# Attention and two MLPs on one core: the first swapped keys go ahead of the first values on SyncE

## The chip, the cores and the metric

One core of a Trainium2 chip. Its engines are TensorE (matrix products, writes to PSUM), VectorE, ScalarE, GpSimd and SyncE; SyncE does no arithmetic here, it only issues transfers, which 16 DMA engines carry out. Each engine works through its own list of instructions in order, and they meet at semaphores. The metric is the time of one execution on the device in microseconds (us); the smaller is the better.

## The reference

The kernel computes an attention over q, k and v with rotary embedding, and then two MLP blocks on its output. All inputs and outputs are fp32. Batch 4, 8 heads, 576 positions, head size 64, model width 512.

```python
def _attn_ref(q, k, v):                      # (4, 8, 576, 64) each
    def rotate(x):
        x1, x2 = (x[..., :half], x[..., half:])
        return np.concatenate([x1 * cos - x2 * sin, x1 * sin + x2 * cos], axis=-1)
    q_rot, k_rot = (rotate(q), rotate(k))
    scores = 1.0 / np.sqrt(D) * np.matmul(q_rot, k_rot.transpose(0, 1, 3, 2))
    attn = np.exp(scores - np.max(scores, axis=-1, keepdims=True))
    attn = attn / (np.sum(attn, axis=-1, keepdims=True) + 1e-09)
    return np.matmul(attn, v)

def _moe_ref(x, g_ln, w_ch1, w_ch2):         # x: (4, 576, 512), w_ch1: (512, 2048)
    xn = (x - mu) / np.sqrt(var + 1e-06) * g_ln
    return x + np.maximum(xn @ w_ch1, 0.0) @ w_ch2

def _moe2_ref(x, w_in, g_ln, w_sg, b_sg, w_out):
    h = gelu_tanh(x @ w_in)                  # (4, 576, 1024), split into u and v
    v_s = np.einsum('ts,bsd->btd', w_sg, layernorm(v) * g_ln) + b_sg[None, :, None]
    return x + (u * v_s) @ w_out
```

## The kernel before

The attention comes first, then the two MLPs. The 32 heads are worked through in 16 pairs. Each pair has 2 x 576 rows of queries and keys; 576 is four tiles of 128 and a tail of 64, and the tails of the two heads share one tile. Products are made in a reduced format, so each operand is split into a high and a low part: `qk_split` holds both side by side, 64 + 64 columns. TensorE transposes this into `stack`, where the high part lies in 64 partitions and the low part in the other 64. The scores need each part of the queries with each part of the keys, so a second copy of the keys with its halves exchanged is wanted: `swapped_k` for the first head of a pair and a part of `stack` for the second. SyncE makes it by transfers inside the chip, in `swap_keys`: two transfers of 64 partitions per head, and for the second head three more for the tails (one of 128 partitions, two of 64).

The order of the work is written out by hand, one function `body(r)` per engine, run for each round r; a round works at several pairs at once. For the first pair there is a path of its own at the start: VectorE does its rotary embedding (`first_rope`), while GpSimd does it for all later pairs. On TensorE, `idle(n)` issues n products of zeros into a bank that nobody reads; they stand where TensorE has nothing else to do in the first rounds.

SyncE's list (L699 and on) begins with the first pair's keys (`load`: one transfer for the 2 x 512 rows of the four full tiles, one for the two tails), then the identity. It waits until these keys are there and issues the two rotary tables and the keys and queries of the second pair; then the values of the first pair (`load_v`, three transfers), and the two vectors `g1c` and `g2c`, which scale the inputs of the MLPs. Only then comes the first `swap_keys`, in `body(-1)`. ScalarE issues the first table and the queries of the first pair. What waits for these:

- `dve.wait_ge(qk_in[0][1], 32)` in `first_rope`: VectorE starts when the keys' two transfers have landed (each counts 16); the same with `qk_in[0][0]` for the queries.
- `wait_freed(sp, p, ...)` in `swap_keys`: SyncE waits until ScalarE has copied the transposed keys and tails into `stack` (`copy_stack`, L1057, and `copy_stack_tails`, L1068).
- `wait_stacks` in TensorE's `score`: the scores of a head wait for its swapped keys (L2014), and the fifth tile of a pair, that of the two tails (L2007), for those of both heads and, ahead of its second half, for `tails_swapped`.
- The scores of each tile go to one of two banks; VectorE takes the maximum (L1500) and ScalarE the exponential (L1088) before the bank is used again.
- GpSimd's chain for the second pair (L836, L851, L870) waits for its keys and table; ScalarE converts its results in `second_high` (L1124), GpSimd makes the low parts (L879).
- The first values are first read by ScalarE in `v_high` (L1075), behind the second `second_high`.

Of the kernel before, what the change touches and what calls it, by code (L numbers as in the profile page):

```python
# [58 lines left out]
def pair(n):  # L59
    return Pair(n, n % 2, (n, n))  # L60


def attention_and_mlps(nc, q, k, v, g1, w1, w2, win, g2, wsg, bsg, wout, out):
# [3 lines left out]
    B, H, S, D = q.shape  # L67
    P = 128
    NT = 4
# [28 lines left out]
    with keep:  # L98
# [332 lines left out]
        def is_round(r, which):  # L431
            return r.ends == (which, which)
# [33 lines left out]
        def load(eng, p, which):  # L466

            src, dst, done = (q_h, k_h)[which], raw_tiles(p, which), qk_in[p.odd][which]
            eng.dma_start(dst.rearrange("p (h t) d -> p h t d", h=2)[:, :, 0:NT],
                          src[bass.ds(p.i * 2, 2), 0:NT * P, :].rearrange("h (p t) d -> p h t d", t=NT)).then_inc(done, 16)  # L470
            eng.dma_start(dst[:, NT, :], src[bass.ds(p.i * 2, 2), NT * P:S, :]).then_inc(done, 16)

        def wait_loaded(eng, p, which):
            eng.wait_ge(qk_in[p.odd][which], p.i * 16 + (32 - 16 * p.odd))

        def load_v(sp, p):
            sp.dma_start(v_raw[:, 0:2 * NT, :].rearrange("p (h t) d -> p h t d", h=2),
                         v_h[bass.ds(p.i * 2, 2), 0:NT * P, :].rearrange("h (p t) d -> p h t d", t=NT)).then_inc(v_in, 16)
            for h in range(2):
                sp.dma_start(v_raw[TAIL * h:TAIL * (h + 1), 2 * NT + h, :],  # L480
                             v_h[bass.ds(p.i * 2 + h, 1), NT * P:S, :].rearrange("h p d -> p (h d)")).then_inc(v_in, 16)
# [218 lines left out]
        def _(sp):  # L700
            load(sp, pair(0), 1)
            sp.dma_start(ident[:, :], eye_dram).then_inc(ident_in, 16)
            sp.wait_ge(qk_in[0][1], 32)
            for which in (1, 0):
                sp.dma_start(rotary[:, which].rearrange("p a t d -> p (a t d)"), table_dram[:, which]).then_inc(table_in[which], 16)
                load(sp, pair(1), which)
            sp.wait_ge(zeroed, 1)
            load_v(sp, pair(0))
            with nc.allow_non_contiguous_dma(reason="two vectors of 512 elements"):
                sp.dma_start(g1c[:, :], g1.rearrange("(c p) -> p c", p=P)).then_inc(const_in, 16)  # L710
                sp.dma_start(g2c[:, :], g2.rearrange("(c p) -> p c", p=P)).then_inc(const_in, 16)

            def load_qk(p, which):

# [40 lines left out]
            def body(r):  # L755
                load_qk(r + 2, 1)
                load_values(r)
                swap_keys(r, 1)
                keep_o(r - 2, 0)
                load_qk(r + 2, 0)  # L760
                keep_o(r - 2, 1)
                swap_keys(r + 1, 0)
                if is_round(r, PAIRS - 2):
                    for f in range(2):
                        load_weights(f)
                if is_round(r, PAIRS - 1):
                    for f in range(2, 4):
                        sp.wait_ge(w_lo, f - 1)
                        load_weights(f)
# [661 lines left out]
        def _(dve):  # L1431
# [33 lines left out]
            def first_rope():  # L1465

                own, other = slice(0, NT + 1), slice(NT + 1, NQK)
                dve.wait_ge(first_table_in, 16)
                dve.wait_ge(qk_in[0][1], 32)
                first_products(1, own)  # L1470
                dve.wait_ge(first_rot, 3)
                first_add(1, own)
                dve.wait_ge(qk_in[0][0], 32)
                first_products(0, own)
                dve.wait_ge(first_rot, 7)
                first_add(0, own)
# [471 lines left out]
        def _(pe):  # L1948
# [165 lines left out]
            def idle(count):  # L2114

                for _ in range(count):
                    nc.tensor.matmul(ring_ps[0][:, :], zeros[:, 0:P], zeros, start=True, stop=True)

            pe.wait_ge(zeroed_stack, 1)
            idle(16)  # L2120
            pe.wait_ge(ident_ready, 1)

            def body(r):
# [342 lines left out]
```

## Time and profile before

| | |
|---|---|
| median of 3 runs | 926.32 us (925.91 to 927.9) |
| the profiled execution | 925.61 us |
| its span, first to last instruction | 923.8 us |
| TensorE matmul busy | 910.2 us, 99% of the span |
| TensorE weight load | 843.7 us, 91% |
| VectorE | 696.3 us, 75% |
| GpSimd | 557.6 us, 60% |
| ScalarE | 544.2 us, 59% |
| mean granted TensorE clock | 0.997 of full speed |
| DMA | 45.52 MB, 49 GB/s on the mean |

The span is what the trace covers, the time of an execution is some 2 us more. In the slices of the page (23.1 us each) TensorE's busy share is 7 tenths in the first, 8 in the last and 9 or more in all others. Busy time of a queue (SPq is SyncE's) is the issuing of a transfer, not the transfer; from issue to landing is told apart. The granted clock is the share of 2.4 GHz at which TensorE's array was clocked, so 0.50 is 1.2 GHz. In a table by stretches the busy times stand in the order PE (TensorE's products), PEld (its weight loads), DVE (VectorE), ACT (ScalarE) and POOL (GpSimd), each with the number of instructions; behind them the granted clock, the mean busy share of the 16 DMA engines (it can be a little over 1, since packets overlap) and what they moved.

### The profile page before, as it was taken

What the parts mean: (1) busy time and instruction counts of PE and PEld (TensorE: products, weight loads), DVE (VectorE), ACT (ScalarE), POOL (GpSimd) and SP (SyncE); (2) the same over time, 40 slices, a digit from 0 to 9 for tenths busy, and PEclk for the clock granted to TensorE, in tenths of its full rate; (3) what the DMA queues carried; (4) which work ended last, traced back from release to release, by engine and by line L of the source; (5) the groups of instructions that cost most, each with busy time, mean ns of one, the idle gap of its engine ahead of it and who ended that gap; (6) DMA issues with size and microseconds to landing.
All of it is one profiled execution on the core that took longest, in us unless ns stands there. A gap on an engine that the chain in (4) does not pass through costs nothing.

```text
span 923.8 us, 18259 instructions
## 1 busy us (share of the span) xinstructions
PE 910.2 (99%) x6188; PEld 843.7 (91%) x6188; DVE 696.3 (75%) x1150; ACT 544.2 (59%) x1186; POOL 557.6 (60%) x550
## 2 busy tenths in 40 slices
PE   7999999999999999999999999999999999999998
PEld 5899999999999899998899899899888989989897
DVE  5889889889899899933777788789998572664624
ACT  3999999999998566634555555465564222202110
POOL 4999899899967567574666678758976210010100
PEclk9999999999999999999999999999999999999999
DMA  6243343243232333000000000001300001010011
GB/s 183 69 111 83 84 106 96 71 105 99 71 81 76 102 102 97 23 2 1 1 1 1 1 1 1 1 24 48 113 3 2 1 1 46 1 54 5 1 46 58
DMA packets 48778, 45.52 MB, mean 49 GB/s; under 512 B 17920, under 2 KB 38656, under 8 KB 48576
## 3 DMA queue, kind: packets, MB, share of 16 engines
q1 hardware_dynamic: 48158, 44.01, 17.0%
q8 instruction: 44, 0.72, 0.3%
q10 hardware_dynamic: 546, 0.54, 0.2%
q14 instruction: 30, 0.25, 0.1%
HBM read 28.81 MB, written 4.72 MB: 36 GB/s over the span
## 4 chain that ended last, share of the span: by engine, by line
PE 89%; DVE 7%; ACT 2%; issue 1%; SPq 1%; DMA 1%; ACTq 0%
PE fc_ps L2207 16%; PE seven_ps L2237 14%; PE ring_ps L2078 9%; PE scores_ps L2014 7%; PE wide_ps L2406 6%; PE ring_ps L2025 6%; PE bank_ps L2362 6%; PE wide_ps L2385 6%; PE bank_ps L2420 5%; PE seven_ps L2287 2%; DVE lefts L1687 2%; PE seven_ps L2207 2%; DVE hid_sums L1675 2%; PE ring_ps L1959 2%; PE scores_ps L2007 2%
## 5 line engine op out<-in xcount | busy, mean ns | idle before, releaser
L2207 PE MATMUL fc_ps<-xT,W1s 128*128 128x512 f32 (+1 forms) x828 | 191.1, 379 | 0.4 <-ACT hid L1193 0.3
L2237 PE MATMUL seven_ps<-rights,lefts 128*128 128x256 f32 x1344 | 173.6, 284 | 0.0
L2237 PEld LDWEIGHTS seven_ps<-rights,lefts 128*128 128x128 f32 x1344 | 169.5, 191 | 4.4
L2207 PEld LDWEIGHTS fc_ps<-xT,W1s 128*128 128x128 f32 x828 | 146.1, 189 | 27.8 <-ACT hid L1193 1.3
L1500 DVE TENSOR_REDUCE nmax<-scores_ps 128x1 f32<-128x576 f32 x144 | 106.9, 752 | 20.1 <-PE scores_ps L2014 17.2
L981 POOL TENSOR_TENSOR rights<-w_rest,rights 128x256 fp32r<-128x256 f32 x84 | 81.1, 965 | 54.0 <-ACT rights L1236 54.0
L1088 ACT ACTIVATE E<-scores_ps,nmax 128x576 f32<-128x576 f32 x128 | 95.6, 748 | 8.8 <-DVE nmax L1500 8.1
L1043 POOL TENSOR_TENSOR rstd<-ve,power 128x1 f32<-128x1 f32 x18 | 14.4, 799 | 138.9 <-DVE ve L1869 138.9
L1509 DVE TENSOR_TENSOR prob_lo<-ring_ps,prob_hi 128x512 fp32r<-128x512 f32 x144 | 95.4, 682 | 3.6 <-ACT prob_hi L1102 2.0
L2014 PE MATMUL scores_ps<-stack 128*128 128x288 f32 x384 | 88.3, 316 | 3.4 <-DMA swapped_k<-stack 3.4
L1102 ACT ACTIVATE prob_hi<-ring_ps 128x512 fp32r<-128x512 f32 x144 | 85.4, 613 | 1.3 <-PE ring_ps L2025 0.5
L1217 ACT ACTIVATE lefts<-hid_sums 128x256 fp32r<-128x256 f32 (+1 forms) x96 | 46.7, 486 | 57.3 <-DVE hid_sums L1675 55.7
L1675 DVE TENSOR_TENSOR hid_sums<-hid 128x256 f32<-128x256 f32 x64 | 48.8, 763 | 41.5 <-ACT hid L1193 41.0
L2025 PE MATMUL ring_ps<-ident,E 128*128 128x128 f32 x512 | 75.4, 274 | 0.9 <-DVE prob_lo L1509 0.8
L2078 PE MATMUL ring_ps<-prob_hi,v_split 128*128 128x288 f32 x256 | 76.1, 316 | 0.0
L1687 DVE TENSOR_TENSOR lefts<-hid_sums,lefts 128x256 fp32r<-128x256 f32 (+1 forms) x96 | 73.9, 773 | 1.4 <-ACT lefts L1217 1.2
L1193 ACT ACTIVATE hid<-fc_ps 128x512 f32<-128x512 f32 x61 | 36.2, 594 | 62.3 <-PE fc_ps L2207 62.3
L2078 PE MATMUL ring_ps<-prob_lo,v_split 128*128 128x288 f32 x256 | 70.7, 294 | 0.0
L2014 PEld LDWEIGHTS scores_ps<-stack 128*128 128x128 f32 x384 | 60.9, 190 | 5.0 <-DMA swapped_k<-stack 3.8
L2025 PEld LDWEIGHTS ring_ps<-ident,E 128*128 128x128 f32 x512 | 59.7, 141 | 2.6 <-issue 0.8
L2406 PE MATMUL wide_ps<-wsT,v_hat 128*128 128x288 f32 x448 | 60.2, 295 | 0.0
L2406 PEld LDWEIGHTS wide_ps<-wsT,v_hat 128*128 128x128 f32 x448 | 59.5, 188 | 0.0
(191 smaller groups left out, 2080.1 us busy)
## 6 DMA issues: line engine op xcount, KB each, us to landing
swapped_k<-stack SPq DMA_DIRECT2D x32, 144.0 KB, 2.4
stack<-stack SPq DMA_DIRECT2D x32, 144.0 KB, 2.5
w_raw<-in_w SPq DMA_DIRECT2D x18, 256.0 KB, 2.9
qk_raw<-in_k SPq DMA_DIRECT2D x16, 256.0 KB
v_raw<-in_v SPq DMA_DIRECT2D x16, 256.0 KB, 2.8
qk_raw<-in_q SPq DMA_DIRECT2D x15, 256.0 KB
w_rest<-in_w SPq DMA_DIRECT2D x7, 512.0 KB, 4.0
out<-out_sb SPq DMA_DIRECT2D x14, 256.0 KB, 2.4
```

The source lines that it names most:

```text
L981: nc.gpsimd.tensor_tensor(rights[:, k, 1, :], src, rights[:, k, 0, :].bitcast(f32), ALU.subtract).then_inc(right_lo, 1)
L1088: nc.scalar.activation(dst, src, ACT.Exp, bias=nmax[:, s:s + 1], accum_out=rowsum[:, p.odd, s:s + 1]).then_inc(expd, 1)
L1102: nc.scalar.activation(dst, src, ACT.Copy).then_inc(prob_hi_s, 1)
L1500: nc.vector.tensor_reduce(nmax[:, s:s + 1], scored(p, s), axis=AX.XY, op=ALU.max, negate=True).then_inc(maxed, 1)
L1509: read_out(nc.vector.tensor_tensor(dst, src, hi.bitcast(f32), ALU.subtract), job, h)
L1687: nc.vector.tensor_tensor(dst, src, high.bitcast(f32), ALU.subtract).then_inc(left_lo, 1)
L2014: mm = nc.tensor.matmul(ps[:, half, 0:HALF], queries, keys, start=(m == 0), stop=(m == 1))
L2025: mm = nc.tensor.transpose(bank(f"G{t}", h)[:, P * c:P * c + P], E[:, t, at + P * c:at + P * c + P], ident[:, :])
L2078: mm = nc.tensor.matmul(bank(job, h)[:, 0:HALF], values, moving, start=(c == 0 and n == 0), stop=(c == NT and n == 1))
L2207: mm = nc.tensor.matmul(fc1_bank(n, f)[:, 0:cols], W1s[:, slot1(f), w, c, :], xT[:, x, c, 0:cols], start=first, stop=(c == DC - 1 and x == 1))
L2237: mm = nc.tensor.matmul(seven_ps[k][:, 2 * P * a:2 * P * (a + 1)], lefts[:, k, x, P * a:P * (a + 1)], rights[:, k, w, :], start=(g == 0 an ...
L2406: mm = nc.tensor.matmul(wide_ps[j % 2][:, half, 0:HALF], v_hat[:, a, c, P * j:P * j + P], wsT[:, w, c, HALF * half:HALF * (half + 1)], sta ...
```

## The change

Five edits. The two tails of the first pair's keys, and of its queries, are brought by two transfers of 64 rows each, where one transfer with a source of 2 x 64 rows brought them; the counts that wait for them go from 32 to 48 (and for the later even pairs by 16 too). On SyncE the first values move from the start of the list to the end of `body(-1)`, behind the first `swap_keys`, and the two vectors to the end of `body(0)`, behind that of the second pair's first head. TensorE's first run of idle products has 18 instead of 16.

```diff
+            if is_round(p, 0):
+                for h in range(2):
+                    eng.dma_start(dst[TAIL * h:TAIL * (h + 1), NT, :], src[h, NT * P:S, :]).then_inc(done, 16)
+                return
             eng.dma_start(dst[:, NT, :], src[bass.ds(p.i * 2, 2), NT * P:S, :]).then_inc(done, 16)
 
         def wait_loaded(eng, p, which):
-            eng.wait_ge(qk_in[p.odd][which], p.i * 16 + (32 - 16 * p.odd))
+            eng.wait_ge(qk_in[p.odd][which], p.i * 16 + (48 - 32 * p.odd))
...
-            sp.wait_ge(qk_in[0][1], 32)
+            sp.wait_ge(qk_in[0][1], 48)
...
-            sp.wait_ge(zeroed, 1)
-            load_v(sp, pair(0))
-            with nc.allow_non_contiguous_dma(reason="two vectors of 512 elements"):
-                sp.dma_start(g1c[:, :], g1.rearrange("(c p) -> p c", p=P)).then_inc(const_in, 16)
-                sp.dma_start(g2c[:, :], g2.rearrange("(c p) -> p c", p=P)).then_inc(const_in, 16)
+
+            def first_values():
+                sp.wait_ge(zeroed, 1)
+                load_v(sp, pair(0))
+
+            def load_gains():
+                with nc.allow_non_contiguous_dma(reason="two vectors of 512 elements"):
+                    sp.dma_start(g1c[:, :], g1.rearrange("(c p) -> p c", p=P)).then_inc(const_in, 16)
+                    sp.dma_start(g2c[:, :], g2.rearrange("(c p) -> p c", p=P)).then_inc(const_in, 16)
...
                 swap_keys(r + 1, 0)
+                if is_round(r, -1):
+                    first_values()
+                if is_round(r, 0):
+                    load_gains()
...
-                dve.wait_ge(qk_in[0][1], 32)
+                dve.wait_ge(qk_in[0][1], 48)
...
-                dve.wait_ge(qk_in[0][0], 32)
+                dve.wait_ge(qk_in[0][0], 48)
...
             pe.wait_ge(zeroed_stack, 1)
-            idle(16)
+            idle(18)
```

SyncE's list before, from the second pair's queries to the second head's swap (`swapped_k<-stack` is the first head's swap, `stack<-stack` the second's; in brackets the semaphore that an issue waits for):

```order
L469 DMA qk_raw<-in_q 128x2x256
L471 DMA qk_raw<-in_q 128x1x64
L477 DMA v_raw<-in_v 128x2x256 [waits zeroed]
L480 DMA v_raw<-in_v 64x64 x2
L710 DMA g1c<-in_g 128x4x1
L711 DMA g2c<-in_g 128x4x1
L738 DMA swapped_k<-stack 64x576 [waits freed3]
L738 DMA swapped_k<-stack 64x576
L469 DMA qk_raw<-in_k 128x2x256 [waits first_k_lo1]
L471 DMA qk_raw<-in_k 128x1x64
L738 DMA stack<-stack 64x576 [waits freed2]
L738 DMA stack<-stack 64x576
```

The same place of SyncE's list after the change, up to the two vectors in their new place:

```order
L475 DMA qk_raw<-in_q 128x1x64
L746 DMA swapped_k<-stack 64x576 [waits freed3]
L746 DMA swapped_k<-stack 64x576
L481 DMA v_raw<-in_v 128x2x256 [waits zeroed]
L484 DMA v_raw<-in_v 64x64 x2
...
L752 DMA stack<-stack 64x64 x2
L469 DMA qk_raw<-in_q 128x2x256 [waits first_q_lo1]
L475 DMA qk_raw<-in_q 128x1x64
L746 DMA swapped_k<-stack 64x576 [waits freed3]
L746 DMA swapped_k<-stack 64x576
L718 DMA g1c<-in_g 128x4x1
L719 DMA g2c<-in_g 128x4x1
```

The swap has moved ahead of three issues for the values and two for the vectors; the vectors now stand behind the second pair's first swap. The first rows of SyncE's list before:

```order
L469 DMA qk_raw<-in_k 128x2x256
L471 DMA qk_raw<-in_k 128x1x64
L702 DMA ident<-eye 128x128
L705 DMA rotary<-rotary_table 128x1152 [waits k_in0]
```

and after:

```order
L469 DMA qk_raw<-in_k 128x2x256
L473 DMA qk_raw<-in_k 64x64 x2
L706 DMA ident<-eye 128x128
L709 DMA rotary<-rotary_table 128x1152 [waits k_in0]
```

One transfer has become two, ahead of the identity. ScalarE's list has the same for the queries. The lists of VectorE and GpSimd are unchanged, and on TensorE only the count of the first idle products is another.

## Rows read from the trace of the kernel before

**Rows 1.** The waits of 0 to 30 us: total, times, longest.

```profile
DVE E L1442 <- DMA qk_raw<-in_k: 4.0, 1, 4.0
...
PE scores_ps L2014 <- DMA swapped_k<-stack: 3.4, 1, 3.4
```

**Rows 2.** The chain of waits, 0 to 60 us: start, duration, what.

```profile
13.77 3.14 DMA swapped_k<-stack
```

**Rows 3.** Timeline, 0 to 30 us: start, duration, work, [idle before, releaser].

```profile
1.24 0.72 SPq L471 DMA_DIRECT2D qk_raw<-in_k  x1
...
1.46 6.52 PE L2117 MATMUL ring_ps<-stack 128*128 128x512 f32 x16 [1.46 <-DVE stack L1432]
...
5.77 0.49 DVE L1442 SCALAR_TENSOR_TENSOR E<-qk_raw,xhat 128x320 f32<-128x320 f32 x1 [4.01 <-DMA qk_raw<-in_k]
...
6.84 0.31 ACT L1129 ACTIVATE ident_r<-ident 128x128 fp32r<-128x128 f32 x1 [2.65 <-DMA ident<-eye]
...
8.68 1.98 SPq L477 DMA_DIRECT2D v_raw<-in_v  x1
...
9.20 0.50 PE L1959 MATMUL ring_ps<-ident_r,qk_split 128*128 128x128 f32 x4 [1.22 <-DVE qk_split L1457]
...
10.71 0.39 ACT L1068 ACTIVATE stack<-ring_ps 128x256 fp32r<-128x256 f32 x1 [0.38 <-PE ring_ps L1974]
...
11.39 2.23 POOL L836 TENSOR_TENSOR rot<-qk_raw,rotary 128x576 f32<-128x576 f32 x1 [10.42 <-DMA qk_raw<-in_k]
...
11.91 0.59 SPq L710 DMA_DIRECT2D g1c<-in_g  x1
...
12.65 0.93 PE L2117 MATMUL ring_ps<-stack 128*128 128x512 f32 x3
...
13.21 1.15 SPq L738 DMA_DIRECT2D swapped_k<-stack  x2
...
16.95 0.40 PE L2014 MATMUL scores_ps<-stack 128*128 128x288 f32 x1 [3.36 <-DMA swapped_k<-stack]
...
17.46 1.24 SPq L744 DMA_DIRECT2D stack<-stack  x2
...
18.12 2.79 POOL L870 TENSOR_TENSOR rot<-rot,cross 128x576 f32<-128x576 f32 x2
...
21.18 0.76 DVE L1500 TENSOR_REDUCE nmax<-scores_ps 128x1 f32<-128x576 f32 x1 [0.79 <-PE scores_ps L2014]
...
22.70 0.67 ACT L1124 ACTIVATE qk_split<-rot 128x576 fp32r<-128x576 f32 x1
...
23.99 0.68 ACT L1124 ACTIVATE qk_split<-rot 128x576 fp32r<-128x576 f32 x1
...
25.67 0.75 ACT L1088 ACTIVATE E_tail<-scores_ps,nmax 128x576 f32<-128x576 f32 x1
```

**Rows 4.** Table by stretches: stretch, its length, busy times, clock, DMA share, GB/s.

```profile
3.50:4.50 1.00, 1.00 (x4) 0.80 (x3) 0.00 (x0) 0.69 (x1) 0.00 (x0) 1.00 1.04 351
4.50:6.40 1.90, 1.90 (x6) 1.41 (x6) 0.63 (x2) 0.00 (x0) 0.00 (x0) 1.00 0.17 39
13.00:14.50 1.50, 0.58 (x3) 0.14 (x1) 0.91 (x1) 0.45 (x1) 1.50 (x2) 1.00 0.73 126
17.50:19.50 2.00, 2.00 (x12) 1.99 (x11) 0.76 (x1) 0.96 (x2) 2.00 (x3) 0.50 0.53 120
24.00:26.00 2.00, 2.00 (x16) 1.75 (x14) 1.29 (x2) 2.00 (x6) 2.00 (x2) 1.00 0.00 0
```

**Rows 5.** DMA issues (0 to 20 us; the page's): KB each, landing.

```profile
stack<-stack SPq DMA_DIRECT2D x2, 16.0 KB, 2.0
...
swapped_k<-stack SPq DMA_DIRECT2D x32, 144.0 KB, 2.4
```

**Rows 6.** Timeline, 35 to 40 us, of SyncE and of TensorE.

```profile
35.42 1.25 SPq L744 DMA_DIRECT2D stack<-stack  x2
...
39.49 0.56 PE L2007 MATMUL scores_ps<-stack 128*128 128x288 f32 x3
```

## The prediction

> **What bounds the kernel now.** The table of busy shares comes first: TensorE is busy 99% of the 923.8 us span, so the steady part can't be reached from SyncE, and only a stretch in which TensorE is starved can give time. The waits of the first 30 us show where that is: TensorE waits 3.4 us for the swapped keys, and before that VectorE 4.0 us for the first keys [rows 1]. The chain of waits runs through both; the landing of the swapped keys alone is 3.14 us of it [rows 2]. What lies between them on SyncE's queue I took from the timeline [rows 3], and how the DMA engines and TensorE's clock stood from the table by stretches [rows 4]. What is to be seen there:
>
> - The first keys. Their tail is issued at 1.24, right behind their main part, and VectorE starts at 5.77 [rows 3]. From 3.5 to 4.5 us the 16 DMA engines are full and move 351 GB/s; from 4.5 to 6.4 us they show a busy share of 0.17 and 39 GB/s, some 74 KB in 1.9 us [rows 4]. The two tails that are then under way (keys, queries) are 64 KB. So nearly everything had landed at 4.5 us, and the rest came over a few engines. The wait for the keys is a wait for that rest.
> - The swap. Its source is complete when ScalarE ends the copy of the stack's tails, 10.71 + 0.39 = 11.10. SyncE issues the swap at 13.21, 2.1 us later, since it first issues the values (8.68, the first issue alone 1.98 us, then two more) and the two vectors (from 11.91, each some 0.6 us) [rows 3].
> - After the swap has landed (16.95) TensorE is not at its full rate: from 17.5 to 19.5 us the granted clock is 0.50, that is 1.2 GHz, after 3.4 us without work; from 24 to 26 it is 1.00 [rows 4], as the page has it from 21 on.
>
> **The change part by part.**
>
> *Two transfers for each tail of the first pair.* The old source has an outer dimension of 2 (the heads), the new ones have 64 rows each. That is the one difference in shape I see that fits "few engines". If each new transfer spreads as the other transfers do, the keys are whole when the full-rate stretch ends, at 4.5 us or before. The floor: the second tail is issued some 0.6 us behind the first (1.24), so at about 1.8, and 16 KB transfers inside the chip landed 2.0 us after issue [rows 5], which gives 3.8. I take 4.2 (3.8 to 4.5) for VectorE's start: 5.77 - 4.2 = 1.55 us earlier. The cost is one more issue of about 0.6 us on SyncE and one on ScalarE. On ScalarE it is covered by the 2.65 us in which that engine waits for the identity, to 6.84 [rows 3]. On SyncE it moves the identity's issue 0.5 us back, so that even without a freer queue it would be there at 7.3, ahead of the first transposes.
>
> Here the Trainium skill speaks from both sides. "DMA: Bandwidth & Descriptors", "Why a DMA increments its semaphore by 16 and not by 1", says that the number of engines is the largest up to 16 that divides the slowest dimensions of both sides: 2 for the old tail, 16 for each new one; by that rule the sum is the 1.55 us above, and the share of 0.17 in [rows 4] agrees. The same page, "Rules for kernel authors", says of "Two transfers to disjoint partition halves: Don't bother — they serialize"; taken by itself it gives rival A below, and it supposes halves that already spread over all engines, which the trace does not show of this tail.
>
> *TensorE's first filler, 18 instead of 16.* 16 of them take 6.52 us from 1.46 and end at 7.98; the first transposes (L1959) follow at 9.20, when VectorE has the low part of the keys [rows 3]. With VectorE 1.55 us earlier these would be ready at 7.65, so now the filler is late: 18 end at 8.4 if the last two go at the pace of the later filler (three in 0.93 us, 0.22 from one to the next), at 8.8 if all go at 6.52 / 16 = 0.41. I take 8.4. So of the 1.55 us only 0.8 arrive at the first transposes. This is a loss of about 0.75 us against the same change with 16; if the keys don't come earlier, the two extra lie in the gap of 1.22 us and cost nothing.
>
> *The swap ahead of the values.* After the transposes at 8.4, two fillers (0.44) and the tails' transposes bring TensorE to 9.2; the copy of the first stack (0.54 after the transposes, 0.6 long) ends at 9.55, and the tails' copy of 0.39 at about 9.95. SyncE is free then: the tables and the second pair, issued as soon as the first keys are there (now 4.15), take it 3.0 us, up to the values at 8.68 before [rows 3], which makes 7.1. The swap is issued at 10.0 instead of 13.21. Its second half, 0.56 later, takes the median 2.4 us [rows 5], and 3.14 at worst as here [rows 2]: it lands between 13.0 and 13.7. TensorE's own work up to there (last filler 12.65 + 0.93 = 13.58 before) comes 0.8 us earlier, at 12.8. I take 13.1 for the first scores: 16.95 - 13.1 = 3.85 us earlier.
>
> *The clock.* TensorE then stands 0.3 to 0.9 us instead of 3.4, so I expect no stretch at 1.2 GHz there. From the first scores to ScalarE's L1124 the trace has 22.70 - 16.95 = 5.75 us. At full rate a tile's scores take some 0.75 us to their end, the maximum 0.76 and the exponential 0.75 + 0.2 with its sum [rows 3], with the gaps 2.4 us; the third tile reuses the first one's bank, so its exponential ends after two such passages, 4.8 us behind the first scores: 17.9. That is 0.95 us more.
>
> *What is late next.* ScalarE's L1124 converts what GpSimd made for the second pair, and GpSimd's two last sums run from 18.12 for 2.79 us, so the first is done at 19.5 and the second at 20.9; that chain started at 11.39, when the second pair's keys had landed [rows 3]. These keys are issued 1.55 us earlier now, so the sums come at 17.95 and 19.35. ScalarE's two conversions, at 22.70 and 23.99 before, come at 18.0 and 19.4: 4.7 and 4.6 us earlier. From here on ScalarE has no break (2.00 of the 2.00 us from 24 to 26) [rows 4], so this shift is what the second round inherits.
>
> The other wait is for the tails of the swapped keys in the fifth score tile (L2007). SyncE now has after the swap (10.0 to 11.15): the values (0.47 to 1.98 + 1.17), the third pair's keys (1.2), the second head's swap (1.2), one transfer of 0.6 and two of 1.24 together (17.46 before) [rows 3], so the last is issued at 16.5 to 18.0 and lands 2.0 to 2.9 us later, 18.5 to 20.9. The exponential of that tile was at 25.67 [rows 3]; scores to 0.4 and a maximum of 0.8 after the landing make 19.8 to 22.1. At the near end this doesn't bind, at the far end it cuts the gain to 3.6 us. The values are issued by 12.9 and first read right after the second conversion, at 20.1: covered.
>
> *The two vectors a round later.* They are issued behind the second pair's first swap and push everything behind it by 1.25 us: the next keys, the values, the second head's swap and its tails, whose last is issued at 36.05 (35.42 + half of 1.25) [rows 6] and lands 2.0 to 2.3 us later, at 38.2, while the second half of the tile that needs it begins at 39.76 (the last of three matmuls from 39.49 on, 0.13 apart) [rows 6]. So 1.5 us of slack against 1.25: hidden, with nothing to spare. Their small elements also cost the DMA engines something: from 13.0 to 14.5 us, with both under way, these moved 126 GB/s at a share of 0.73 [rows 4]. If that is added, 0 to 1.0 us is lost. I take 0. The vectors are first needed after the attention, hundreds of us on.
>
> **Sum.** 4.6 us at ScalarE's second conversion, less 0.4 as a half-way charge for the tails of the swapped keys and the vectors: 4.2 us. The profiled execution has 923.8 us of span and 925.61 in all, which is 0.7 us under the median of 926.32; the span becomes 919.6, and the time 926.32 - 4.2 = 922.1. By its own unknowns it is 921.2 to 922.9 (a gain of 5.1, if the clock and all landings come out at their near ends, to 3.4).
>
> **Rivals.**
>
> A. The tails don't land earlier (two halves one after the other). Then VectorE starts at 5.8 and GpSimd's sums stay at 20.9; the swap goes out at 11.1, lands at 14.1 to 14.4, and ScalarE's second conversion can't come before 20.9 instead of 23.99: at most 3.1 us, and with the tails of the swapped keys landing at about 20.5 some 2.8. Time 923.5. For it: the total of bytes and descriptors is the same. Against it: the 0.17 share from 4.5 to 6.4 us.
>
> B. The swap is put out earlier and lands hardly earlier, because it queues behind the tables and the second pair (1.8 MB, two tables of 576 KB and twice 288). The values and vectors no longer stand ahead of it, which is 0.3 MB or about 1 us, and the queue starts 1.5 us earlier, but part of this is taken by the second pair's tails, which still come the old way. The gain would be about 1.3 us, 925.0. Against it: the tables start earlier by the same 1.5 us, and at the 351 GB/s of [rows 4] 1.8 MB take 5 us from about 5.2, so they are through near 10.5, when the swap has just been issued.
>
> C. Slower. The two vectors, in their new place, hold up the second pair's swapped tails so long that TensorE stands at 39.8 in every such case and drops to 1.2 GHz. The price is 1.25 us of issue plus what their small elements take from the engines; from 1.5 us on it costs, and to be slower by 0.2% than before it has to be 1.5 + 4.2 + 1.9 = 7.6 us. The measured loss of rate (126 instead of 351 GB/s for 1.5 us) is 1.0 us, so the trace gives 2.3 us and a loss of 0.8, which leaves a gain of 3.4. For a net loss to 928.5 it needs three times that.
>
> **How the numbers follow.** Forecast 0.64, A 0.20, B 0.12, C 0.04. What a measurement can tell from no change is 0.2%, 1.9 us, so to 924.4. Forecast and A are faster by more than that (0.84, and 0.03 of B, where the gain is larger than I put it): 0.87. The rest of B is no change: 0.09. C is slower: 0.04. The range takes in the forecast with both ends and A: 921.0 to 924.1.
>
> **What would show it.** In the changed profile: VectorE's first product at 4.2 (5.8 is rival A); no stretch of DMA share under 0.2 ahead of it; the filler of 18 ending at 8.4 with no gap behind it (a gap says that the tails came late); the swap issued at 10.0 and no wait of TensorE over 1 us behind it; the clock at 1.00 throughout 13 to 20 us; ScalarE's two conversions at 18.0 and 19.4, released by GpSimd rather than by its own exponentials; nothing that waits for swapped keys at 35 us. Wrong it is if TensorE's first scores come later than 14.5, or if the lead of 4 us at 20 us is gone at 40.

## The result and the profile after

The changed kernel takes 925.03 us (median of 20 runs, 924.28 to 926.70), the kernel before 926.54 (20 runs, 925.70 to 927.90). The ratio is 0.9984 with a 95% interval of 0.9978 to 0.9990: 1.5 us less, 0.9 to 2.0. The forecast was 922.1 with a range of 921.0 to 924.1, so the direction was right and the size was not: 4.2 us were expected. The profiled execution of the change has a span of 923.5 us and 925.28 in all; that of before (923.8, 925.61) was shorter than any of its 20 runs, so the two traces show only 0.3 of the 1.5 us. The traces have to carry the mechanism here, and the medians the size.

The waits of the first 30 us in the changed kernel (total, times, longest) answer to [rows 1]:

```profile
DVE E L1454 <- DMA qk_raw<-in_k: 4.2, 1, 4.2
...
PE scores_ps L2026 <- DMA swapped_k<-stack: 2.9, 1, 2.9
```

Both waits are still there: VectorE waits 4.2 us for the first keys (4.0 before), TensorE 2.9 us for the swapped ones (3.4 before). The timeline of 0 to 30 us after the change (start, duration, work, in brackets the idle time before and what ended it) answers to [rows 3]:

```profile
1.24 1.21 SPq L473 DMA_DIRECT2D qk_raw<-in_k  x2
...
1.45 6.80 PE L2129 MATMUL ring_ps<-stack 128*128 128x512 f32 x18 [1.45 <-DVE stack L1444]
...
5.90 0.49 DVE L1454 SCALAR_TENSOR_TENSOR E<-qk_raw,xhat 128x320 f32<-128x320 f32 x1 [4.15 <-DMA qk_raw<-in_k]
...
6.22 0.31 ACT L1141 ACTIVATE ident_r<-ident 128x128 fp32r<-128x128 f32 x1 [1.95 <-DMA ident<-eye]
...
9.34 0.51 PE L1971 MATMUL ring_ps<-ident_r,qk_split 128*128 128x128 f32 x4 [1.09 <-DVE qk_split L1469]
...
10.85 0.38 ACT L1080 ACTIVATE stack<-ring_ps 128x256 fp32r<-128x256 f32 x1 [0.37 <-PE ring_ps L1986]
...
11.26 1.19 SPq L746 DMA_DIRECT2D swapped_k<-stack  x2
...
11.36 2.41 POOL L848 TENSOR_TENSOR rot<-qk_raw,rotary 128x576 f32<-128x576 f32 x1 [10.39 <-DMA qk_raw<-in_k]
...
12.49 0.58 SPq L481 DMA_DIRECT2D v_raw<-in_v  x1
...
12.79 0.93 PE L2129 MATMUL ring_ps<-stack 128*128 128x512 f32 x3
...
16.61 0.40 PE L2026 MATMUL scores_ps<-stack 128*128 128x288 f32 x1 [2.89 <-DMA swapped_k<-stack]
...
18.27 2.80 POOL L882 TENSOR_TENSOR rot<-rot,cross 128x576 f32<-128x576 f32 x2
...
22.35 0.67 ACT L1136 ACTIVATE qk_split<-rot 128x576 fp32r<-128x576 f32 x1
...
25.32 0.75 ACT L1100 ACTIVATE E_tail<-scores_ps,nmax 128x576 f32<-128x576 f32 x1
```

The keys' tail is issued twice (1.24, two of 0.6), the fillers are 18 and end at 8.25, and the swap is issued at 11.26 directly behind its source (10.85 + 0.38), two microseconds ahead of where it was. But VectorE starts at 5.90, not earlier than before, and the first scores at 16.61, 0.34 us earlier than before. The chain of waits over 0 to 60 us shows where the two microseconds went:

```profile
1.87 3.93 DMA qk_raw<-in_k
...
11.85 4.71 DMA swapped_k<-stack
```

The swap took 4.71 us to land where it had taken 3.14 [rows 2]. And the table by stretches (busy times, clock, DMA share and GB/s in the order of [rows 4]):

```profile
3.50:4.50 1.00, 1.00 (x4) 0.80 (x3) 0.00 (x0) 0.77 (x1) 0.00 (x0) 1.00 1.12 356
5.00:5.80 0.80, 0.80 (x3) 0.66 (x2) 0.00 (x0) 0.00 (x0) 0.00 (x0) 1.00 0.00 0
16.90:20.20 3.30, 3.30 (x16) 3.05 (x16) 1.52 (x2) 1.41 (x4) 3.30 (x4) 0.50 0.60 127
```

From 5.0 to 5.8 us nothing is moved at all, and still VectorE waits. And TensorE's clock is at 0.50, 1.2 GHz, from 16.9 to 20.2 us, after 2.9 us without work. From the first scores on, each of the 672 products of scores lies 0.3 to 0.4 us earlier than in the trace of before, to the end of the attention: in these two traces what is won or lost at the start is passed on whole.

The trace also records when each transfer's completion counts arrive: 16 for a transfer with 64 or 128 rows outermost, 2 for a tail by the old form, with the two heads outermost. It does not name the DMA engine of a count. I read the number of counts as the number of engines; the busy share of 0.17 of 16 engines from 4.5 to 6.4 us [rows 4] fits that (2 of 16 are 0.125). These are the arrivals in us from the span's start (number of counts in brackets):

```
                           before                             after
first keys, main           3.85-4.19 (16)                     3.87-4.21 (16)
first keys, tails          5.65-5.66 (2)                      4.89-5.79 (32)
first queries, main+tail   4.61-4.93 (16), 6.58-6.63 (2)      4.69-6.00 (48)
identity                   4.80-5.08 (14), 6.76-6.82 (2)      5.56-6.20 (16)
last row of the keys' tails moved at    5.32                  4.61
second pair's queries      11.81-13.45 (16), 14.05-14.22 (2)  12.04-14.76 (16), 15.02-15.24 (2)
first swap                 15.44-16.60 (31), 16.90 (1)        13.66-15.92 (30), 16.29 (1), 16.56 (1)
```

Two things are to be read here. The bytes of the keys' tails did come 0.7 us earlier (4.61 against 5.32), but their 32 counts arrive among 96 of that moment, and the 96 are spread over 1.5 us, one every 16 ns. And of the swap's 32 counts 30 are there at 15.92, the last two at 16.29 and 16.56, behind the two counts of the second pair's tail of queries (15.02 and 15.24), which still comes by the old form. The identity in the trace of before shows the same more clearly: it is issued behind the tails of the keys, 14 of its 16 counts are there at 5.08, and the other two come at 6.76 and 6.82, behind the two of the queries' tail (6.63). With those tails split its counts come together (5.56 to 6.20). For the swap the two stand off by little; the experiments have to show that two engines hold it up.

### The profile page after: what moved, and what is told of

The parts are those of the page before. It is cut to its first block, busy times and chain, and to the rows that moved or that the text cites. A ratio compares the mean times of both kernels' runs of the same rounds, so it can differ in the third digit from the quotient of the medians.

```text
span 923.5 us, 18265 instructions
## 1 busy us (share of the span) xinstructions
PE 910.5 (99%) x6190; PEld 844.1 (91%) x6190; DVE 696.1 (75%) x1150; ACT 543.7 (59%) x1186; POOL 557.1 (60%) x550
## 4 chain that ended last, share of the span: by engine, by line
PE 89%; DVE 7%; ACT 2%; DMA 1%; issue 1%; SPq 0%; ACTq 0%; DVEq 0%
PE fc_ps L2219 16%; PE seven_ps L2249 14%; PE ring_ps L2090 9%; PE scores_ps L2026 7%; PE wide_ps L2418 6%; PE ring_ps L2037 6%; PE bank_ps L2374 6%; PE wide_ps L2397 6%; PE bank_ps L2432 5%; PE seven_ps L2299 2%; DVE lefts L1699 2%; PE seven_ps L2219 2%; DVE hid_sums L1687 2%; PE ring_ps L1971 2%; PE scores_ps L2019 2%; DVE winS L1831 1%
```

## The experiments

Two pairs of theories stood to be told apart. For the first keys: *counts* (completion counts arrive one after another, so splitting buys bytes and pays in counts) against *bytes*. For the swap: *two engines* (its last parts queue behind the second pair's tails on the two engines that carry these) against *all the bytes ahead of it*. "Before" below is the kernel before, measured together with each group of runs on the same chip; its medians were 926.29, 926.59, 926.48 and 926.45 us. A ratio compares a run with its own before. The edits are shown without the counts that are waited for, which follow the number of transfers.

### The parts alone

**Tails only**: the kernel before with the first pair's tails split.

```diff
+            if is_round(p, 0):
+                for h in range(2):
+                    eng.dma_start(dst[TAIL * h:TAIL * (h + 1), NT, :], src[h, NT * P:S, :]).then_inc(done, 16)
+                return
```

> The kernel before with the first pair's tails in two transfers each, nothing else. Count theory (completion counts of transfers arrive one after another, about 16 ns each, so more counts cost what the earlier data give): VectorE starts at 5.8 to 5.9 us as in both kernels, while the DMA engines stand still from 5.0 on; time within 0.3 us of before. Rival (the tails' part of the change is what gave the measured 1.5 us): 1 to 1.5 us faster than before.

926.69 us (11 runs), ratio 0.9999 (0.9990 to 1.0009): worth nothing by itself. SyncE's queue in its trace:

```profile
5.69 0.33 SPq L709 DMA_DIRECT2D rotary<-rotary_table  x1
...
8.94 2.61 SPq L481 DMA_DIRECT2D v_raw<-in_v  x1
...
14.66 1.16 SPq L742 DMA_DIRECT2D swapped_k<-stack  x2
```

The keys are there at 5.69, about as before, and the values' first issue is held for 2.61 us, the issue that took 1.98 in [rows 3].

**Order only**: SyncE's list of the change, whole tails, 16 fillers.

```diff
-            sp.wait_ge(zeroed, 1)
-            load_v(sp, pair(0))
...
                 swap_keys(r + 1, 0)
+                if is_round(r, -1):
+                    first_values()
+                if is_round(r, 0):
+                    load_gains()
```

> The kernel before with SyncE's list alone reordered (swap ahead of the first values, vectors a round later), whole tails, 16 fillers. Theory: this part carries all of the gain; VectorE at 5.8, swap issued at 11.1 to 11.2, scores at 16.5, time 1.3 to 1.7 us under before (0.9982 to 0.9986). Rival (the parts need each other, since whole tails of the first pair hold up two engines): scores at 16.9, no gain.

924.38 us (8 runs), ratio 0.9979 (0.9968 to 0.9989): the whole gain of the change, 1.9 us between medians (the change's own 1.5 lies within the interval). Its profiled execution, 925.58, is the longest of the eight. Swap issued at 11.12, scores at 15.91. Some of what is won goes again at 38 us. TensorE there (start, duration, work):

```profile
38.02 0.29 PE L2086 MATMUL ring_ps<-prob_lo,v_split 128*128 128x288 f32 x1
38.39 0.37 PE L2015 MATMUL scores_ps<-stack 128*128 128x288 f32 x1
...
38.73 0.61 PE L2015 MATMUL scores_ps<-stack 128*128 128x288 f32 x3
39.18 0.29 PE L2015 MATMUL scores_ps<-swapped_k,stack 128*128 128x288 f32 x1
```

and SyncE ahead of it:

```profile
32.30 2.15 SPq L480 DMA_DIRECT2D v_raw<-in_v  x2
...
36.42 1.25 SPq L748 DMA_DIRECT2D stack<-stack  x2
```

TensorE's products otherwise start every 0.13 us, but the tile that needs both heads' swapped keys (L2015) starts 0.37 us behind the product ahead of it, and its sixth product is late again: against the trace of before the lead falls from 1.09 to 0.70 us over this tile. The two small issues of the values take 2.15 us here and 1.14 before, right behind the two vectors. That is the slack of 1.5 us of the prediction, used up in this execution.

**16 fillers**: the changed kernel with them.

```diff
-            idle(18)
+            idle(16)
```

> The changed kernel with 16 fillers instead of 18 at the start. Both theories: the fillers end well before the transposes (7.8 against 9.3), so the time is that of the changed kernel within 0.3 us. If the clock at the transposes depends on them, it is granted 0.50 after 8 us and the time is over 0.5 us longer.

925.25 us (11 runs), ratio 0.9987 (0.9978 to 0.9996), against 0.9984 for the change: no difference that can be told. The fillers weren't late, since VectorE wasn't early.

### The first keys

**Only the keys' tails split** (the queries' tail whole, as before).

```diff
-            if is_round(p, 0):
+            if is_round(p, 0) and which == 1:
```

> The changed kernel, but only the keys' tails of the first pair come by two transfers, the queries' by one as before. Count theory (about 16 ns for each completion count, keys' and queries' mixed): 30 counts fewer compete, so VectorE starts 0.3 to 0.5 us earlier, 5.4 to 5.6. Data theory (VectorE starts a fixed time after the keys' last bytes): the keys' bytes are through by 4.6 in both, so VectorE starts at 5.9 as in the changed kernel.

VectorE starts at 5.65 against 5.90, in between the two; 926.02 us (11 runs), ratio 0.9987 (0.9978 to 0.9997). But this start tells nothing: in the eight traces of kernels that load the first pair exactly as the change does it lies anywhere from 5.59 to 6.07.

**Four transfers for each tail**: 32 rows each.

```diff
-                for h in range(2):
-                    eng.dma_start(dst[TAIL * h:TAIL * (h + 1), NT, :], src[h, NT * P:S, :]).then_inc(done, 16)
+                for h in range(4):
+                    eng.dma_start(dst[32 * h:32 * (h + 1), NT, :],
+                                  src[h // 2, NT * P + 32 * (h % 2):NT * P + 32 * (h % 2) + 32, :]).then_inc(done, 16)
```

> The changed kernel with each tail of the first pair in four transfers of 32 rows instead of two of 64: the same bytes and rows, twice the completion counts (64 more), two more issues on each queue. Count theory: VectorE starts 0.7 to 1.1 us later, at 6.6 to 7.0, and the DMA engines move nothing for 1.5 us or more ahead of it. Data theory: only the issues cost, the last at 3.0 instead of 1.9 us, bytes through by 5.2, VectorE at 5.9 to 6.3.

VectorE at 6.36: 0.46 later than in the change and 0.3 beyond the scatter of the eight traces, but short of the 0.7 to 1.1 of the count theory and just above the data theory's 6.3. The counts of the queries, the identity and the last 48 of the keys, 144 in all, arrive from 4.82 to 6.78, one every 14 ns; the last row of all of them is moved at 5.20. 925.96 us (10 runs), ratio 0.9996 (0.9986 to 1.0005).

**The tail ahead of the main part**: whole tails, order only, but the first pair's tail issued first.

```diff
+            if is_round(p, 0):
+                eng.dma_start(dst[:, NT, :], src[bass.ds(p.i * 2, 2), NT * P:S, :]).then_inc(done, 16)
             eng.dma_start(dst.rearrange("p (h t) d -> p h t d", h=2)[:, :, 0:NT],
...
-            eng.dma_start(dst[:, NT, :], src[bass.ds(p.i * 2, 2), NT * P:S, :]).then_inc(done, 16)
+            if not is_round(p, 0):
+                eng.dma_start(dst[:, NT, :], src[bass.ds(p.i * 2, 2), NT * P:S, :]).then_inc(done, 16)
```

> The reordered kernel with whole tails (one transfer per tail, 16 fillers), but for the first pair the tail is issued ahead of the main part, on SyncE and ScalarE. Count theory: the two tails' few counts come early, the keys' main part ends the wait, whose counts were there at 4.2 us; the tail's rows delay it on two engines by about 1 us: VectorE at 4.6 to 5.3, and the time 0.3 to 0.8 us under the reordered kernel. Rival (the wait is bound by total bytes): VectorE at 5.8.

A miss for the count theory as I had put it: VectorE at 6.51. The keys' 16 main counts come at 4.54 to 4.78 (14) and at 5.35 and 6.40: the two engines that had the tails first are behind with everything else, and their last 1 KB rows are moved at 5.94. Here bytes on two engines decide, as I read it, not counts. 924.94 us (11 runs), ratio 0.9985 (0.9975 to 0.9994).

**The queries a little later**: ScalarE makes one small copy, which loads its table, ahead of the queries' issue.

```diff
+            act.wait_ge(zeroed_stack, 1)
+            nc.scalar.activation(rowsum[:, 0, 0:1], zeros[:, 0:1].bitcast(f32), ACT.Copy)
             load(act, pair(0), 0)
```

> The changed kernel, but ScalarE loads its function table (by one element's copy) before it issues the first pair's queries instead of after, so these start 1.5 to 2 us later. Count and byte theory together: the keys' bytes are through by 3.7 and no counts of the queries mix with theirs, so VectorE starts at 4.5 to 4.9 instead of 5.9; the queries land at 6.0 to 6.4 where VectorE needs them 1.4 us after its start, so the net at the first transposes is 0.3 to 0.9 us. The time is 0 to 1 us under the changed kernel. Rival (a fixed time of transfer set-up decides): VectorE at 5.7 or later.

The issue moved by 0.25 us only (1.44 instead of 1.19), since ScalarE's queue issues while the table loads (1.19 to 2.47), so the edit tested less than I meant. VectorE still starts at 5.29, 0.6 us earlier than in the change and 0.3 below the scatter: the first 32 of the keys' 48 counts arrive at 3.82 to 4.33 and the rest by 5.19. 925.19 us (11 runs), ratio 0.9981 (0.9972 to 0.9990), not more than the change itself gives.

### The swap

**The second pair's tails split too.**

```diff
-            if is_round(p, 0):
+            if is_round(p, 0) or is_round(p, 1):
                 for h in range(2):
-                    eng.dma_start(dst[TAIL * h:TAIL * (h + 1), NT, :], src[h, NT * P:S, :]).then_inc(done, 16)
+                    eng.dma_start(dst[TAIL * h:TAIL * (h + 1), NT, :], src[p.i * 2 + h, NT * P:S, :]).then_inc(done, 16)
```

> The changed kernel with the second pair's tails in two transfers each as well. Two-engine theory (the swap's last parts queue behind the second pair's tails, which lie on two engines): the swap's landing after its last issue falls from 4.7 to 3 us or less, scores at 15 to 15.5 instead of 16.6, time 1 to 1.8 us under the changed kernel. Byte theory (the swap waits for the 1.8 MB ahead of it, however they lie): landing stays at 4.3 to 4.7 us and the scores at 16.3 to 16.6.

923.05 us (5 runs), ratio 0.9966 (0.9952 to 0.9980): 3.2 us under before. The swap and the first scores in its trace:

```profile
11.18 1.15 SPq L746 DMA_DIRECT2D swapped_k<-stack  x2
```

```profile
14.26 0.40 PE L2026 MATMUL scores_ps<-stack 128*128 128x288 f32 x1 [0.63 <-DMA swapped_k<-stack]
```

Issued at 11.18, its second half some 0.6 us later, and all 32 counts there at 13.32 to 14.22: about 2.4 us for the second half. The scores start at 14.26, 0.7 us sooner even than the two-engine theory's 15 and 2.4 us ahead of the change; the same bytes stand ahead of the swap, so the byte theory has fallen. How fast they move is what changed: from 10 to 11 us the DMA engines move 346 GB/s here, at a share of 0.92, and 230 GB/s, at 0.76, in the changed kernel. The clock is granted whole throughout.

**Both pairs' tails split, SyncE's list in the old order**, 16 fillers; against the kernel before:

```diff
+            if is_round(p, 0) or is_round(p, 1):
+                for h in range(2):
+                    eng.dma_start(dst[TAIL * h:TAIL * (h + 1), NT, :], src[p.i * 2 + h, NT * P:S, :]).then_inc(done, 16)
+                return
```

> The kernel before with both pairs' tails in two transfers each and nothing else (SyncE's list in the old order). Two-engine theory: the values' first issue is no longer held up (0.6 us instead of 2.0 to 2.6), so the swap goes out at 12.0 to 12.5 instead of 13.2 or 14.7, and lands under 3 us after its second issue: scores at 15.3 to 15.8, time 1 to 2 us under before. Byte theory: the issue is held up as before, scores at 16.9 or later, no gain.

924.27 us (8 runs), ratio 0.9978 (0.9968 to 0.9989), 2.2 us. SyncE's queue:

```profile
9.93 0.59 SPq L481 DMA_DIRECT2D v_raw<-in_v  x1
...
12.91 1.15 SPq L742 DMA_DIRECT2D swapped_k<-stack  x2
```

The values' issue takes 0.59 instead of 1.98 or 2.61 us. So that long issue, too, came with the whole tails of the second pair: SyncE is held while the two engines are behind. The swap goes out at 12.91, later than the 12.0 to 12.5 expected. Scores at 15.99, although this execution had the clock at 0.50 for twice as long:

```profile
15.50:22.20 6.70, 6.21 (x24) 5.76 (x25) 2.27 (x3) 2.84 (x7) 5.40 (x5) 0.50 0.52 141
```

**Only the second pair's tails split**, with the new order and the vectors in a gap (below), 16 fillers; against the kernel with both pairs' tails split and the vectors in the gap.

```diff
-            if is_round(p, 0) or is_round(p, 1):
+            if is_round(p, 1):
```

> The reordered list with the vectors in the gap of round 0, whole tails for the first pair, two transfers for the second pair's tails, 16 fillers. Two-engine theory (all of the gain beyond the changed kernel is the second pair's tails; the first pair's two transfers are worth nothing): VectorE at 5.7, scores at 14.0 to 14.4, time 922.4 to 923.1, equal to the run with both pairs' tails split and the vectors moved. Rival (the first pair's transfers matter too, by freeing the two engines early): 0.5 us or more over that run.

923.79 us (6 runs), ratio 0.9968 (0.9956 to 0.9980), against 922.68 for the same with the first pair's tails split and 18 fillers. The medians speak for the rival, by 1.1 us, but the intervals overlap (0.9960, 0.9947 to 0.9974), so it is not shown. Its chain of waits:

```profile
1.24 5.21 DMA qk_raw<-in_k
...
12.45 3.69 DMA swapped_k<-stack
```

One of the two counts of the keys' whole tail came at 5.51, the other at 6.45, so VectorE started at 6.55. The other two kernels with whole tails first, before and order only, have it at 5.77 and 5.76, so one late count in this execution is behind the start. The swap's last two counts, 15.75 and 16.14, also stood over 0.6 us behind the other 30 (15.09), as they would if two engines were behind from the first pair's tails on; one trace doesn't show it.

### The clock and the vectors

**The gap filled**, in the changed kernel, ahead of the first scores:

```diff
                 make_stack(r, 1, 1)
                 if is_round(r, 0):
-                    idle(3)
+                    idle(14)
```

> The changed kernel with 14 instead of 3 fillers ahead of the first scores, so that TensorE works through most of the wait for the swapped keys. Clock theory: no stretch at 1.2 GHz from 17 to 20.5 us, the first scores at 16.6 as before, ScalarE's first L1136 at 21.5 instead of 22.35; time 0.6 to 1.0 us under the changed kernel. Rival (the banks, not the clock, set the pace of the first tiles): clock 1.00 and no gain.

The clock is as expected:

```profile
17.50:20.00 2.50, 2.17 (x14) 1.73 (x14) 1.26 (x2) 1.10 (x2) 2.50 (x3) 1.00 0.54 122
```

and from the first scores (17.76) to ScalarE's L1136 (22.65) it takes 4.89 us instead of 5.74 (16.61 to 22.35): the clock's price is 0.85 us in these two traces (the fillers left a stand of 1.35 us ahead of the scores). But in this execution the swap had landed at 17.72 only, one count being late by itself, so the time of 925.02 us (11 runs), ratio 0.9982 (0.9973 to 0.9991), is not clear of the change's.

**The vectors in the gap**: issued behind the third pair's queries, where SyncE stands still for 9 us.

```diff
                 load_qk(r + 2, 0)
+                if is_round(r, 0):
+                    load_gains()
                 keep_o(r - 2, 1)
                 swap_keys(r + 1, 0)
-                if is_round(r, 0):
-                    load_gains()
```

> The changed kernel with the two vectors issued in the same round ahead of the second pair's swap instead of behind it (between the third pair's queries at 19.3 and the swap at 29, where SyncE has nothing to do). Theory (in their place of the change they push the second head's swap of the second pair by 1.2 us, which in some executions reaches TensorE): that swap's tails land over 1 us ahead of the tile that needs them, and the time is 0 to 0.8 us under the changed kernel. Rival (hidden either way): no difference.

925.85 us (11 runs), ratio 0.9990 (0.9981 to 0.9999): no gain; the trace has the swap's last counts at 17.25 and the second pair's swap 2.92 us in landing.

**Both pairs' tails split, and the vectors in the gap**: the two edits above in one kernel, `if is_round(p, 0) or is_round(p, 1):` and `load_gains()` ahead of `keep_o(r - 2, 1)`.

> Both pairs' tails in two transfers, the swap ahead of the values, the vectors issued in the gap of round 0: the run that split the second pair's tails too, and the vectors moved. Scores at 14.2 to 14.4 and no clock drop as in that run; time equal to it or up to 0.8 us less: 922.3 to 923.1. Rival (the banks and ScalarE set the pace whatever the vectors do): exactly the same time.

922.68 us (5 runs, 922.53 to 923.21), ratio 0.9960 (0.9947 to 0.9974): the fastest, 3.8 us under before and under the change too. In its trace:

```profile
11.01 1.15 SPq L746 DMA_DIRECT2D swapped_k<-stack  x2
...
14.06 0.40 PE L2026 MATMUL scores_ps<-stack 128*128 128x288 f32 x1 [0.58 <-DMA swapped_k<-stack]
...
19.52 0.69 ACT L1136 ACTIVATE qk_split<-rot 128x576 fp32r<-128x576 f32 x1 [0.49 <-POOL rot L882]
```

```profile
10.64 2.87 POOL L848 TENSOR_TENSOR rot<-qk_raw,rotary 128x576 f32<-128x576 f32 x1 [9.67 <-DMA qk_raw<-in_k]
...
18.06 2.81 POOL L882 TENSOR_TENSOR rot<-rot,cross 128x576 f32<-128x576 f32 x2
```

With the swap out of the way, ScalarE's conversion at 19.52 is released by GpSimd (0.49 us of waiting), whose chain begins when the second pair's keys have landed. That is what the prediction had as next in line. The run without the vectors' move has the same wait (19.72), and the 0.4 us between the two medians is within the noise.

**All of it, with the later queries**: that kernel with the copy of one element ahead of `load(act, pair(0), 0)`.

> Both pairs' tails in two transfers, swap ahead of the values, vectors in the gap of round 0, and the first pair's queries issued behind the request for the function table. The start of VectorE at 5.3 instead of 5.7 to 5.9 should pass through whole, since no lagging engine hides it: scores at 13.7 to 13.9, time 0.3 to 0.5 us under the run without the later queries, 922.2 to 922.4. Rival (the swap waits for the bytes of tables and second pair, which start with VectorE's wait): the same 0.4 us, as they start earlier too; if neither, 922.7.

922.85 us (5 runs, 922.30 to 924.11), ratio 0.9961 (0.9947 to 0.9975). VectorE at 5.48, but the scores at 15.19: one count of the second pair's keys came at 11.27 where the other 47 were there at 10.15, and the swap's last at 15.15 where 30 of 32 were there at 14.02. In this execution it didn't pass through, and the medians don't differ.

## Why the prediction was wrong, point by point

1. *VectorE's start, 4.2 (3.8 to 4.5).* It failed: 5.90. What [rows 4] shows from 4.5 to 6.4 us was read rightly, two engines with the tails, and the split did remove it; the bytes were through at 4.61. Wrong was to take the end of the bytes for the landing. From 5.0 to 5.8 us nothing moves and the last count is at 5.79. The 2.0 us of a small transfer [rows 5] was taken while few others were landing; here 96 counts arrive in 1.5 us. Whether the number of counts sets this is open. For it speak the pace, 14 to 17 ns for each count in the nine traces in which all of the first pair's tails are split and the queries are issued at once (it is 21 to 22 ns in the three in which only the keys' are split or the queries come later), and the starts outside the scatter of 5.59 to 6.07: 6.36 with 64 counts more, 5.29 and 5.48 with the queries' tails issued later. But these shifts are smaller than the count theory gave, and no run changed the counts without changing rows per engine or issues as well. What the part gives by itself is settled: nothing that can be told (0.9999, 0.9990 to 1.0009).
2. *The fillers.* 18 ended at 8.25 (8.4 foreseen), but with VectorE where it was they stood in a gap, and 16 do the same.
3. *The swap's issue.* The 2.0 us from the list's order came as foreseen (13.21 to 11.26); the 1.3 us on top, from step 1, did not. Up to here rival A had the numbers, VectorE at 5.8 and the swap out at 11.1, though not the reason: the halves' bytes did come earlier.
4. *The swap's landing, 2.4 to 3.14 us.* This is the step that cost most: 4.71. Rival B, at 0.12, had the late landing, and its time, 925.0, is the one measured, but that is in part luck: its mechanism was the whole of the 1.8 MB ahead of the swap, which fell with the second pair's tails split; it took step 1's 1.5 us as given; and what the runs then showed, "the second pair's tails, which still come the old way", was only a side remark in it. What I held against it was a sum of bytes (1.8 MB through by 10.5). With step 1 failed, the bytes were later than that in any case (the tables' last rows are moved at 12.90), and a sum over 16 engines says nothing of the two that are behind. The trace of before had the sign of it, in the values' issue held for 1.98 us [rows 3], which I read as a cost of SyncE's list and not as two engines being behind. With split tails for both pairs the landing takes the 2.4 us that were foreseen, at 14.22, in rival A's window of 14.1 to 14.4, and the time is 923.05 where A had 923.5.
5. *The clock.* Foreseen whole, it fell to 1.2 GHz at 16.9, after TensorE had stood for 2.9 us. Where the stand was 0.6 us, or cut to 1.35 by fillers, it stayed whole. In between it went either way: with the order alone, after 2.34 us, it was at 0.50 from 18 to 20 us; with the tail ahead of the main part, after 2.44 us, it stayed at 1.00. Its price was put at 0.95 us and is 0.85.
6. *What is late next*, GpSimd's chain: it did not come into play, as the gain ended before it. In the fastest kernel it does.
7. *The vectors, 1.5 us of slack against 1.25.* In the changed kernel's trace the last counts of the swapped tails are there at 38.97 and the half tile that needs them begins at 39.41: hidden, by 0.4 us. With the order alone 0.4 us was lost there. "Nothing to spare" was about right.
8. *The rest passes the shift on whole.* It does in these traces, 0.3 to 0.4 us in all 672 products; span less the first product with the values is 887.4 us before (36.39), after (36.05) and in the fastest kernel (33.31).

So of the 4.2 us the 1.55 of step 1 came to nothing, and the landing of step 4 took back most of the 2.1 us of the order and with it the clock (step 5).

The Trainium skill's two sentences on split tails, weighed before, can now be told apart. The rule on the number of engines ("DMA: Bandwidth & Descriptors", "Why a DMA increments its semaphore by 16 and not by 1") agrees with the traces: 2 counts for a whole tail, 16 for each half. The rule against two transfers to disjoint partition halves (same page, "Rules for kernel authors") rests, as the page says, on halves that use all 16 engines either way, and these tails did not: with the second pair's cut in two the runs show a gain, 0.9966 against 0.9984. For the first pair alone the time is as if the rule held (ratio 0.9999).

The landing is not one trace's accident. In the nine traces with the new order and whole tails for the second pair the swap's last count came at 15.84 to 17.72; in the three with the new order and both pairs' tails split at 14.0, 14.2 and 15.15.

## What to carry to other kernels

The transfers here whose outermost dimension is 2 ran on two DMA engines, and their cost was not only their own wait: what was issued behind them, spread over all engines, ended only when those two had caught up (4.71 us for the swap instead of 2.4), and the issuing queue itself was held. So look first for such a transfer ahead of one that matters, and cut it along its rows; cutting the first pair's alone bought nothing that could be told. And when a landing is predicted, take it from a landing in a like crowd of transfers, not from bytes over bandwidth and not from a quiet stretch.

## What the runs showed of the hardware

- Bytes are not landings: in the changed kernel, where 96 completion counts arrive together, the last of the keys' counts came 1.2 us after their last row was moved; the 16 counts of the keys' main part alone take 0.34 us (3.85 to 4.19).
- SyncE's issue of a transfer of 256 KB takes 0.4 to 0.6 us, and 1.98 and 2.61 us behind whole tails of the second pair; with those split 0.59.
- The same loads, issued at the same times, let VectorE start at 5.59 to 6.07 us in eight traces. A shift of 0.3 us in one trace says nothing here.
- Single counts come up to 2.2 us after their 15 fellows in some executions (15.00 against 12.82 for one table); also where every transfer up to there is spread over 16 engines, by 1.7 (13.38 against 11.73). What makes one engine late I don't know; no run was made on it.
- A stand of TensorE of 2.34 us was followed by a granted clock of 0.50, one of 2.44 us in another kernel was not, and neither was any of 1.9 us or less.
